# The last network's a and b by Strassen's seven products over blocks of 768 tokens

## The edit

The tokens go in two blocks of 768. Two chunks of weights side by side (256 columns of a or b) and a block's x, both cut into quarters, are multiplied by the Winograd form of Strassen's scheme: seven products of a 256x128 by a 256x384 quarter instead of eight, 2x3 matmuls of 384 columns each. x's quarters and four combinations of them are made once per block by VectorE and split into seven operands XO. The combinations of the weights are made by GpSimd from the loaded chunk and stored as a chunk of their own, so that five chunks per pair are split instead of three. The seven products of a and of b, each in one bank, are added up in SBUF by VectorE (ScalarE copies two). The first three products (of the order in which they run) take plain quarters of x; the third takes a combination of weights. Products with w_out stay at 432 matmuls of 512 columns, into six banks. The ring has nine places. TensorE reads the flag of the first extra window ahead of a wait. All of it, TensorE's order, then VectorE's, then GpSimd's:

```diff
-        NBLK = N // 512
+        NSB, TH = 2, N // 4
+        NPR = FF // 256
+        PAIRS = NSB * NPR
-        NCM = SLOTS // 2 * 3
+        NCM = PAIRS * 5
...
+            first_exists = extra_window_exists(pe, 0)
             wait_split(pe, b_chunk(UNITS // 2 - 1))
...
+            def unit(i, n, s):
+
+                c = NCE + 5 * i + 2 * s
+                wait_split(pe, c + (n not in (0, 1, 6)))
+                if n in (1, 3):
+                    pe.wait_ge((a_act, b_act)[s], 2 * i + (n + 1) // 2)
+                else:
+                    need(pe, (a_dve, b_dve)[s], 6 * i + (0, 0, 1, 0, 2, 3, 5)[n])
+                if s == 0 and i % NPR == 0:
+                    pe.wait_ge(x_lo, 7 * (i // NPR) + n + 1)
+                for k in range(2):
...
+                    last = product(PTP[:, s, 0:TH], w, [x[:, k, :] for x in XO[n]], k == 0, k == 1)
+                last.then_inc((a_ps, b_ps)[s], 1)
+
+            def out_part(i, q, j):
...
+                if j == 0:
+                    wait_split(pe, NCE + 5 * i + 4)
+                    pe.wait_ge(g_lo, 4 * i + q + 1)
...
+                ins = product(OB[t], block_of(GS[q], j * P), wo, first, last)
...
+            for i in range(PAIRS):
+                for n in range(7):
+                    for s in range(2):
+                        unit(i, n, s)
+                        m = 2 * n + s
+                        if m < 9:
+                            out_part(i - 1, 1 + m // 3, m % 3)
+                        elif m < 12:
+                            out_part(i, 0, m - 9)
+            for q in range(1, 4):
+                for j in range(3):
+                    out_part(PAIRS - 1, q, j)
...
+                dve.wait_ge(a_act, 2 * i + 1)
+                dve.wait_ge(a_ps, 7 * i + 2)
+                tt(CQ[0], A, U2[0], ALU.add).then_inc(a_dve, 1)
+                dve.wait_ge(b_act, 2 * i + 1)
+                dve.wait_ge(b_ps, 7 * i + 2)
+                tt(c22, B_, U2[1], ALU.add).then_inc(b_dve, 1)
...
+                tt(CQ[0], c22, CQ[0], ALU.mult).then_inc(g_done, 1)
+                operands(0, 3)
+                product_low(3)
...
+                dve.wait_ge(a_ps, 7 * i + 4)
+                tt(U2[0], A, U2[0], ALU.add).then_inc(a_dve, 1)
+                dve.wait_ge(b_ps, 7 * i + 4)
+                tt(U2[1], B_, U2[1], ALU.add).then_inc(b_dve, 1)
+                operands(0, 4)
...
+                tt(CQ[2], U2[0], CQ[2], ALU.add).then_inc(u4_done, 1)
...
+                tt(c12, U2[1], c12, ALU.add).then_inc(u4_done, 1)
+                operands(0, 5)
+                if i == NPR:
+                    scale_out(0, 0, 1)
+                product_low(0)
+                operands(NPR, 6)
+                dve.wait_ge(a_ps, 7 * i + 5)
+                tt(U3[0], A, U2[0], ALU.add).then_inc(a_dve, 1)
+                if i == NPR:
+                    scale_out(0, 2, 3)
+                dve.wait_ge(b_ps, 7 * i + 5)
+                tt(U3[1], B_, U2[1], ALU.add).then_inc(b_dve, 1)
+                if i == NPR:
+                    scale_out(0, 4, 5)
...
+                chunk(1)
+                operands(0, 6)
+                dve.wait_ge(a_ps, 7 * i + 6)
...
+                tt(CQ[1], A, U3[0], ALU.add).then_inc(a_dve, 1)
+                tt(CQ[2], A, CQ[2], ALU.add).then_inc(a_dve, 1)
+                dve.wait_ge(b_ps, 7 * i + 6)
...
+                tt(c22, B_, U3[1], ALU.add).then_inc(b_dve, 1)
+                tt(c12, B_, c12, ALU.add).then_inc(b_dve, 1)
...
+                tt(CQ[1], c22, CQ[1], ALU.mult).then_inc(g_done, 1)
+                tt(CQ[2], c12, CQ[2], ALU.mult).then_inc(g_done, 1)
+                chunk(2)
+                operands(NPR - 1, 0, 1)
+                if i == NPR - 3:
+                    x_sums(1, 1, 2)
+                if i == NPR - 2:
+                    x_sums(1, 3, 4)
+                dve.wait_ge(a_ps, 7 * i + 7)
+                tt(CQ[3], U3[0], A, ALU.subtract).then_inc(a_dve, 1)
+                dve.wait_ge(b_ps, 7 * i + 7)
+                tt(U3[1], U3[1], B_, ALU.subtract).then_inc(b_dve, 1)
...
+                tt(CQ[3], U3[1], CQ[3], ALU.mult).then_inc(g_done, 1)
+                operands(NPR - 1, 2, 3)
+                product_low(1)
+                product_low(2)
+                chunk(3)
+                operands(NPR - 1, 4)
+                chunk(4)
+                chunk(5)
+                operands(NPR - 1, 5)
...
+            def sums(i, s):
+
+                c = NCE + 5 * i + 2 * s
+                n = 4 * (2 * i + s)
+                pool.wait_ge(w_in[c % NRAW], 16 * (c // NRAW + 1))
+                wait_split(pool, c + 1 - NRAW)
...
+                pool.tensor_tensor(s1, a21, a22, ALU.add).then_inc(mixed, 1)
+                pool.tensor_tensor(s3, a11, a21, ALU.subtract).then_inc(mixed, 1)
+                pool.wait_ge(mixed, n + 1)
+                pool.tensor_tensor(s2, s1, a11, ALU.subtract).then_inc(mixed, 1)
+                pool.wait_ge(mixed, n + 3)
+                pool.tensor_tensor(s4, a12, s2, ALU.subtract).then_inc(mixed, 1)
```

More of the change, by code:

```diff
@@ L37, in lsh_attention_moe_kernel @@
         CH = 1024
-        NRING = 10
+        NRING = 9
         NRAW = 4
@@ L92, in lsh_attention_moe_kernel @@
         HS = [[hb[:, n * TW:(n + 1) * TW] for n in range(2)] for hb in HB]
-        X2S = [take_fr(KC, 512) for _ in range(2)]
-        GS = [[take_fr(512) for _ in range(2)] for _ in range(2)]
+        cl0 = at_fr[0]
+        assert cl0 + 4 * CH <= ring0
+        at_fr = [0]
+        XO = [[take_fr(2, TH) for _ in range(2)] for _ in range(7)]
+        GS = [[take_fr(TH) for _ in range(2)] for _ in range(4)]
         assert at_fr[0] == ring0
@@ L162, in lsh_attention_moe_kernel, with x_parts, x_mix @@
         at_a = [a_xt]
-        OUT = [AR[:, (o := take_a(512)):o + 512] for _ in range(4)]
-        aS, gS = ([AR[:, (o := take_a(512)):o + 512] for _ in range(2)] for _ in range(2))
+        CQ = [AR[:, (o := take_a(TH)):o + TH] for _ in range(4)]
+        U2, U3 = ([AR[:, (o := take_a(TH)):o + TH] for _ in range(2)] for _ in range(2))
+        c22 = AR[:, (o := take_a(TH)):o + TH]
+        c12 = AR[:, (o := take_a(TH)):o + TH]
+        a_t4 = take_a(1024)
+        a_t2, a_t3 = take_a(2 * TH), take_a(2 * TH)
+        OUT = [YT[:, k, 0:512] for k in range(KC)] + [AR[:, (o := a_t4 + n * 512):o + 512] for n in range(2)]
+        assert at_a[0] <= a_yt
+        def x_parts(sb):
+            return [YT[:, 2 * j:2 * j + 2, (2 * sb + c) * TH:(2 * sb + c + 1) * TH] for j in range(2) for c in range(2)]
+        def x_mix(sb, n):
+            if n < 3:
+                return x_parts(sb)[(0, 2, 3)[n]]
+            return carve(AR, {3: a_t2, 4: a_t3, 5: a_t1, 6: a_t4}[n], [2, TH])
         ROWS = [AR[:, a_yt + i * DM:a_yt + (i + 1) * DM] for i in range(NT)]
+        a_t1 = at[0]
         YL, HR = ([AR[:, (o := take(TW)):o + TW] for _ in range(2)] for _ in range(2))
@@ L354, in lsh_attention_moe_kernel @@
         g_lo = sem("product_split")
-        o_ps = sem("out_unit")
+        o_ps = sem("out_quarter")
         o_tile = sem("out_tile_finished")
         o_scaled = sem("out_scaled")
-        o_st = [sem(f"out_stored{t}") for t in range(4)]
+        o_st = [sem(f"out_stored{t}") for t in range(6)]
         def a_chunk(j):
@@ L438, in load @@
                 raw = RAW[c % NRAW]
+                if c >= NCE and (c - NCE) % 5 in (1, 3):
+                    return
                 if c >= NRAW:
                     wait_split(sp, c - NRAW)
+                    if c - NRAW >= NCE and (c - NRAW - NCE) % 5 in (0, 2):
+                        d = c - NRAW + 1
+                        sp.wait_ge(w_in[d % NRAW], 16 * (d // NRAW + 1))
                 if c >= NCE:
[L442 to L445, removed]
+                    j, kind = (c - NCE) // 5 % NPR, (c - NCE) % 5
+                    if kind < 4:
+                        src = (w_a, w_b)[kind // 2].rearrange("(k p) f -> p k f", p=P)[:, :, j * 256:(j + 1) * 256]
                     else:
@@ L510, in _ @@
                 load(c)
-            for t in range(4):
-                sp.wait_ge(o_st[t], 16 * NBLK)
+            for t in range(6):
+                sp.wait_ge(o_st[t], 16 * NSB)
         @block.gpsimd
@@ L642, in _, with scatter @@
                 pool.indirect_dma_start(ROWS[i], None, x_rows, bass.IndirectOffsetOnAxis(ap=tok_i[:, i:i + 1], axis=0)).then_inc(x_in[i], 16)
[L644 to L648, removed]
+            def sums(i, s):
[3 more added lines that the diff above has]
+                wait_split(pool, c + 1 - NRAW)
+                w = RAW[c % NRAW].rearrange("p (k f) -> p k f", k=KC)
+                a11, a12, a21, a22 = (w[:, 2 * j:2 * j + 2, f * P:(f + 1) * P] for f in range(2) for j in range(2))
+                s1, s2, s3, s4 = (RAW[(c + 1) % NRAW][:, m * 256:(m + 1) * 256].rearrange("p (k f) -> p k f", k=2) for m in range(4))
+                pool.tensor_tensor(s1, a21, a22, ALU.add).then_inc(mixed, 1)
[4 more added lines that the diff above has]
```

(218 more changed lines are left out.)

65 lines of the change are left out of this document (36 added, 29 removed).

## What the kernel has to compute

```python
# LSH attention: scores masked by equal buckets, softmax, times v
x = attn_out.transpose(0, 2, 1, 3).reshape(1536, 512)
# routed experts: each token through one of 8 (512 -> 1024 -> 512), scaled by two gates
out[mask] = gate_w[mask, None] * eom[mask, e, None] * (np.maximum(x[mask] @ w1[e], 0.0) @ w2[e])
# last network, 1536 tokens, d_model 512, d_ff 1536
a = x @ w_a
b = x @ w_b
return (a * b @ w_out).astype(np.float32)
```

## Where the time went without the edit

| | before |
|---|---|
| median of 3 runs | 781.36 us (779.93 to 782.51) |
| profiled execution | 779.76 us, span 778.1 us |
| PE busy | 749.8 us (96%), 4312 matmuls |
| DVE busy | 530.9 us (68%) |
| ACT busy | 443.0 us (57%) |
| POOL busy | 170.3 us (22%) |
| chain that ended last | PE 90%, DVE 6% |
| granted TensorE clock, mean | 0.985 |

### One profiled run, no edit

One profiled execution on the slowest core, in us unless ns is written; L12 is line 12 of the kernel. 1 busy time (PEld: TensorE's weight loads), 2 busy tenths in 40 slices (PEclk: granted clock), 3 DMA queues, 4 the chain that ended last, 5 costly groups with the idle time before them and its releaser, 6 DMA issues.

```text
span 778.1 us, 13696 instructions
## 1 busy us (share of the span) xinstructions
PE 749.8 (96%) x4312; PEld 670.6 (86%) x4312; DVE 530.9 (68%) x1091; ACT 443.0 (57%) x884; POOL 170.3 (22%) x223
## 2 busy tenths in 40 slices
PE   7999999999999898999999998999999999999995
PEld 5899999999999887899999996888888888888884
DVE  6999989999999887888888885433454334643322
ACT  4787888778788664677777774324343233432310
POOL 8384434544546316100000000000010000010001
PEclk9999999999999996999999999999999999999999
DMA  4252222323221405756666664322333323342001
GB/s 127 73 187 80 70 74 76 81 68 88 71 76 43 137 11 167 249 193 210 215 206 210 213 209 146 97 96 82 115 115 125 106 82 106 115 132 81 1 1 54
DMA packets 66198, 89.27 MB, mean 115 GB/s; under 512 B 6816, under 2 KB 48736, under 8 KB 66144
## 3 DMA queue, kind: packets, MB, share of 16 engines
q1 hardware_dynamic: 62688, 79.15, 33.4%
q0 software_dynamic: 3456, 9.44, 3.6%
HBM read 74.52 MB, written 6.29 MB: 104 GB/s over the span
## 4 chain that ended last, share of the span: by engine, by line
PE 90%; DVE 6%; issue 1%; DMA 1%; ACT 1%; POOL 0%; POOLq 0%; ACTq 0%; DVEq 0%
PE PTP L1561 25%; PE SP L1561 12%; PE OT L1416 8%; PE SP L1384 8%; PE PTP L1573 7%; PE SP L1580 7%; PE PTP L1435 6%; PE PTP L1574 3%; PE SP L1581 3%; PE PRB L1338 3%; PE OT L1401 3%; PE PRB L1313 2%; DVE FR L919 2%; DVE AR L1025 1%; DVE FR L992 1%
## 5 line engine op out<-in xcount | busy, mean ns | idle before, releaser
L932 DVE TENSOR_TENSOR FR<-AR,FR 128x1024 fp32r<-128x1024 f32 (+3 forms) x191 | 180.9, 959 | 154.3 <-ACT FR L753 124.2
L1561 PE MATMUL PTP<-FR 128*128 128x512 f32 x864 | 203.1, 391 | 3.0 <-DVE FR L932 3.0
L1561 PEld LDWEIGHTS PTP<-FR 128*128 128x128 f32 x864 | 163.2, 189 | 37.3 <-issue 3.3
L753 ACT ACTIVATE FR<-AR 128x1024 fp32r<-128x1024 f32 x114 | 118.4, 1053 | 0.2 <-DMA AR<-in_moe_w_a_dram 0.2
L648 POOL DMA_INDIRECT out_dram<-AR x12 | 11.7, 975 | 447.0 <-DVE AR L1280 445.2
L1561 PE MATMUL SP<-FR 128*128 128x512 f32 x432 | 103.6, 389 | 0.0
L684 ACT ACTIVATE FR<-PTP 128x384 fp32r<-128x384 f32 x188 | 82.7, 496 | 31.7 <-PE PTP L1435 31.4
L670 ACT ACTIVATE AR<-SP,AR 128x768 f32<-128x768 f32 x95 | 95.0, 1000 | 7.2 <-DVE AR L982 5.4
L992 DVE TENSOR_TENSOR FR<-PTP,FR 128x384 fp32r<-128x384 f32 x186 | 94.6, 550 | 2.9 <-ACT FR L684 2.3
L1561 PEld LDWEIGHTS SP<-FR 128*128 128x128 f32 x432 | 81.1, 188 | 16.8
L1025 DVE TENSOR_REDUCE AR<-SP 128x1 f32<-128x768 f32 x96 | 91.3, 951 | 5.5 <-PE SP L1384 3.9
(11 more groups left out here) (150 smaller groups left out, 951.2 us busy)
## 6 DMA issues: line engine op xcount, KB each, us to landing
AR<-in_moe_w_dram SPq DMA_DIRECT2D x64, 512.0 KB, 4.3
AR<-in_moe_w_a_dram SPq DMA_DIRECT2D x18, 512.0 KB, 3.4
AR<-in_moe_w_b_dram SPq DMA_DIRECT2D x18, 512.0 KB, 3.4
AR<-in_moe_w_out_dram SPq DMA_DIRECT2D x18, 512.0 KB, 4.3
FR<-FR SPq DMA_DIRECT2D x32, 192.0 KB, 2.7
AR<-in_q_dram SPq DMA_DIRECT2D x16, 192.0 KB, 2.5
AR<-in_k_dram SPq DMA_DIRECT2D x16, 192.0 KB, 2.4
AR<-in_v_dram SPq DMA_DIRECT2D x16, 192.0 KB, 2.4
```

The costliest lines, as they stand in the source:

```text
L753: act.activation(ring(c)[0], RAW[c % NRAW], ACT.Copy).then_inc(chunk_hi, 1)
L932: return dve.tensor_tensor(out, a, b, op)
L1561: ins = pe.matmul(ps, l, r, start=first and m == 0, stop=last and m == 2)
```

## A guess before measuring

TensorE was taken to bound the last network: 21.5 us saved against 16 at turns, 10 middle, 2.5 first pair and 3.5 tail, with 0.5 back from the early flag. The sum, 10 us slower, was shaded to 787 us, range 773 to 797.

## Timing with the edit

New time over old: 1.0658, so slower.

The kernel became slower: 832.3 us (831.61 to 833.92, four runs) against 780.64 us in the same session, a ratio of 1.0658 with a 95% interval of 1.0639 to 1.0676. The prediction had named the direction (787 us, 773 to 797), but less than a seventh of the size (6 us of 52).

What follows compares the result with a forecast made beforehand.

Steps and rivals of the forecast that it cites:

- Saved products: Last network: 864 products for a and b (195.9 us) become 1,008 of 384 columns (174.4 us), giving TensorE 21.5 us back.
- The first gap of a turn: After the sixth b unit: VectorE needs 3.75 us until a's seventh product is read, TensorE has 2.75 us of work; 1.0 lost.
- the first pair: First pair of 128-column groups in the last network: adds 2.5 us.
- The second gap: Same step between pairs: the next quarter's low part comes about 0.45 us late; eleven such steps cost some 16 us in all.
- The middle pairs: Four pairs: second block's operands (13 operations, about 0.9 us each) and six scalings before reads TensorE waits for; estimated 10 us.
- The hedge: A little off the 10 us sum as middle waits may overlap; if VectorE catches up each turn, 771 us; faster 0.27.
- the tail: End of the last network: dependent last quarters and six stores add 3.5 us.

## Looking back

### Why the prediction was wrong

**The main cause.** TensorE waits 44.0 us in the last network, 0 before, because VectorE reads its single banks and makes its operands too late at fixed places of its program; and the gaps take TensorE's clock down to half, which costs 21.1 us more (1.5 before). Against that stand 21.0 us of products saved. The order alone is worth 28 of the 52 us: with two weight splits moved ahead, and not an operation less, the kernel took 804.15 us instead of 832.3, its waits 26.3 and its half clock 9.9 us.

**Saved products: right, but not all of it arrived.** Forecast were 21.5 us from 0.227 and 0.173 us per product. The products alone are 21.0 us shorter. The mix of both widths runs 1.76 us for six of 384 and three of 512 columns where the old paces give 1.72, in all 6.4 us, so 14.6 arrive. Only the first five or so products behind a change of width or a wait are slower than the old pace; what makes them so is not shown.

**The first gap of a turn: right.** A turn is the step from one pair of 128-column groups to the next; ordinary turns are those outside the first pair, the four middle ones (where the second block's operands are made and the first block's outputs scaled) and the last. The prediction walked through VectorE's order and found 1.0 us lost before a's bank is free; the trace has 1.13 us of idle time, 1.3 from start to start. With two weight splits moved ahead it is gone.

**The second gap: mechanism right, size wrong.** The next quarter's low part was forecast 0.45 us late; TensorE waited 1.22 us for it, and a turn of an ordinary pair costs about 2.6 us of waits from start to start where 1.45 were forecast. The prediction took 0.5 us for an operation of 384 columns wherever it stands. The split in front of the read of a's bank also releases GpSimd's four sums. Beside them a multiplication took 0.95 us, and in a kernel that leaves out the low splits of the weights two low parts of products took 2.08, where they take 0.55 each without GpSimd. With the sums cut to 4 of 128 columns that gap was 0.31 us, and the kernel took 809.25 us. The Trainium skill ("GPSIMD Engine Reference", 1. Specifications) has GpSimd share its SBUF interfaces with VectorE, with contention for VectorE instructions that have two SBUF inputs. The traces here agree: with GpSimd's sums at full width the low parts, which have two SBUF inputs, took 770 ns on average, with the short sums 552, and with one input in PSUM an operation took 554 ns both times. The prediction had no term for it.

**The clock: left out, the largest miss.** The prediction charged a gap with its length alone. In the trace the granted clock falls to 0.5 (1.2 GHz) in the second gap, or at its end, in five of six ordinary turns and stays there for 3.4 us, or up to 10.2 in the middle. That costs 21.1 us in all, 19.6 more than before. When matmuls without use kept TensorE busy in the gaps, that share fell to 4.5 us (the kernel took 827.3 us, because they were longer than the gaps).

**The middle pairs: named, somewhat small.** Forecast 10 us for the second block's operands and the scalings. The four middle pairs take 12.7 us more than four ordinary ones of 27.5 us. In a kernel with two weight splits moved ahead and GpSimd's sums short, leaving the operands out as well took the time from 801.41 to 788.88 us, and a wait of 2.04 us for the scalings remained. The prediction counted 13 operations for these operands; the kernel has eleven, four combinations and seven low parts.

**The hedge was a mistake.** The sum said 10 us slower and I forecast 6, with 27% for faster, on the thought that waits might overlap and VectorE catch up at a turn. VectorE did not: its program has the same order in every pair, and it was idle for 95 us in front of its own PSUM reads while operations without a deadline stood at the turn. Waits forecast came to some 31 us with the tail's (16, 10, 2.5 and about 2), and 44.0 were measured. With the terms as measured (21.0 saved, 44.0 of waits, 19.6 for the clock, 6.4 for the pace) the stage comes out 49.0 us longer, where 10 were forecast: 13 us of the difference are waits sized too small, about half of them in the ordinary turns and most of the rest in the first pair and the middle, and 26 us are two terms that the sum did not have.

**The rival that fell.** VectorE is busy 79% of the span, and one could say that it has too much to do. With all low splits of the later pairs left out (60 us less of busy time) the kernel took 810.05 us, more than the 804.15 with two of a pair's five merely moved.

### What to carry to other kernels

When a change trades matmuls for work on another engine, do not compare busy times. Write down that engine's operations between two reads of the bank that TensorE wants back, and compare their sum with the matmuls that stand in between. Keep long operations without a deadline (splits, sums for later) out of that stretch, and look at what else the signal at their end sets free. A gap of about a microsecond that comes back on every turn can cost more than twice its length (here 0.9 us less of wait at each turn gave back 2.4 us): read the granted clock behind it.

### What the runs showed of the hardware that was not expected

- Two gaps of 1.13 and 1.22 us (0.84 once) with six matmuls between them were followed by 3.4 us at half clock in five of six ordinary pairs; with 1.13 and 0.31 us, in the sixth, there was none. Gaps of 1.14 and 0.31 us, a single one of 0.59, and a single one of 1.26 us (1.56 once) were not either, in any ordinary pair of their kernels. Outside the ordinary pairs the lengths alone did not tell: the same two gaps of 1.74 and 0.31 us were followed by half clock in one kernel and not in another, and the wait of 1.87 us in the last pair was in three kernels of six.
- GpSimd's additions of 128x256 f32 (834 to 906 ns each on average) slowed VectorE's operations with two SBUF operands of 384 columns from 0.55 to 0.95 us or more while they ran, and those with a PSUM operand not at all.
- f32r products took 0.173 us (384 columns) and 0.227 us (512) from the sixth of a row on, but 0.176 to 0.184 and 0.231 to 0.236 directly behind a change of width, so that a mix of six and three takes 2% more than both paces give.
